# Attention units: scores two ahead, six value buffers, row sums from a ones column, constant matmuls at the start

### What is the reference?

```python
batch, n_heads, seq, head_dim = (4, 8, 576, 64)
...
def _attn_ref(q, k, v) -> np.ndarray:
    B, H, S, D = q.shape
    stride = 32
    scale = 1.0 / np.sqrt(D)
    scores = scale * np.matmul(q, k.transpose(0, 1, 3, 2))
    pos = np.arange(S)
    rel = pos[:, None] - pos[None, :]
    mask_local = (rel >= 0) & (rel < stride)
    mask_strided = (rel >= 0) & (pos[None, :] % stride == pos[:, None] % stride)
    masks = np.stack([mask_local if h < H // 2 else mask_strided for h in range(H)], axis=0)
    scores = np.where(masks[None, :, :, :], scores, -1000000000.0)
    scores = scores - np.max(scores, axis=-1, keepdims=True)
    attn = np.exp(scores)
    attn = attn / (np.sum(attn, axis=-1, keepdims=True) + 1e-09)
    return np.matmul(attn, v).astype(np.float32)
```

### What was edited?

The score products run two units ahead of the probabilities instead of one, the tile transposes eight ahead instead of seven, with three buffers for the masked scores. The values have six buffers, each head with 65 columns, the last of them ones; the product with the values then also holds the sum of each row, and the exponentials no longer add up their rows. Twelve matmuls of a constant run on TensorE ahead of the first wait for data.

```diff
 QKB = 6
+VB = 6
+LEAD = 8
+WARM = 12
+DV = DH + 1
 SCALE = DH ** -0.5
...
         ids_now = c("ids_now", [P, 2, 1], U32)
-        neg_max = c("neg_max", [P, 2, HL])
+        neg_max = c("neg_max", [P, 3, HL])
         sums = c("sums", [P, 2, HL])
...
         qk_in = a("qk_in", [QT, QKB, 2, HL * DH])
-        v_in = a("v_in", [P, 4, HL * DH])
+        v_in = a("v_in", [P, VB, HL, DV])
         x_g = a("x_g", [P, 2 * MTT, D])
...
         w = Region(WORK, END)
-        masked = w("masked", [P, 2, HL, P])
+        masked = w("masked", [P, 3, HL, P])
         probs = w("probs", [P, 2, HL, P])
...
         qk_loaded = [sem(f"qk_loaded{i}") for i in range(QKB)]
-        v_loaded = [sem(f"v_loaded{i}") for i in range(4)]
+        v_loaded = [sem(f"v_loaded{i}") for i in range(VB)]
+        v_ones = sem("v_ones")
         qkT_ready = sem("qkT_ready")
...
         def v_target(n):
...
             j = n % UNITS
-            count = sum(16 * (HL if i >= TILES else 1) for i in range(j % 4, j + 1, 4))
+            count = sum(16 * (HL if i >= TILES else 1) for i in range(j % VB, j + 1, VB))
             return count
...
-        V_BATCH = [sum(16 * (HL if i >= TILES else 1) for i in range(r, UNITS, 4)) for r in range(4)]
+        V_BATCH = [sum(16 * (HL if i >= TILES else 1) for i in range(r, UNITS, VB)) for r in range(VB)]
...
         def unit(j):
...
-        FIRST_TILES = [[0, 1], [2, 3], [4, 5], [6, 7, 8]]
+        FIRST_TILES = [[0, 1], [2, 3], [4, 5, 6], [7, 8, 9]]
...
-                    sp.wait_ge(attn_ready, n - 3)
+                    sp.wait_ge(attn_ready, n - VB + 1)
                 if local:
-                    dst = v_in[:, j % 4, :].rearrange("p (h d) -> p h d", h=HL)
-                    sp.dma_start(dst, rows[0]).then_inc(v_loaded[j % 4], 16)
+                    sp.dma_start(v_in[:, j % VB, :, 0:DH], rows[0]).then_inc(v_loaded[j % VB], 16)
                 else:
                     for h in range(HL):
-                        sp.dma_start(v_in[0:nk, j % 4, h * DH:(h + 1) * DH], rows[h])\
-                          .then_inc(v_loaded[j % 4], 16)
+                        sp.dma_start(v_in[0:nk, j % VB, h, 0:DH], rows[h]).then_inc(v_loaded[j % VB], 16)
...
             def chunk(place, src, before=None):
...
                 load_qk(ONE(0), w, w, wait=False)
-                if w < 3:
+                if w < VB - 1:
                     load_v(ONE(0), w, w, wait=False)
...
                 if not last:
-                    load_v(b_of(3), (j + 3) % UNITS, n0 + 3, wait=not (isinstance(n0, int) and n0 == 0))
+                    load_v(b_of(VB - 1), (j + VB - 1) % UNITS, n0 + VB - 1, wait=not (isinstance(n0, int) and n0 == 0))
...
-            for j in range(1, UNITS - 3):
+            for j in range(1, UNITS - VB + 1):
                 loads(lambda o: ONE(B - 1), (B - 1) * UNITS + j, j, qk=False)
...
             def exps(j, n, first=False):
                 _, _, nq, nk, _ = unit(j)
-                r = j % 2
                 act.wait_ge(max_ready, n + 1)
...
                     act.wait_ge(probsT_ready, n - 1)
-                    act.wait_ge(rinv_ready, n - 1)
                 for ch in range(HL):
-                    head = ch % 2 * 2 + ch // 2
-                    last = act.activation(probs[0:nq, r, ch, 0:nk], masked[0:nq, r, ch, 0:nk], ACT.Exp,
-                                          bias=neg_max[0:nq, r, ch:ch + 1],
-                                          accum_out=sums[0:nq, r, head:head + 1])
+                    last = act.activation(probs[0:nq, j % 2, ch, 0:nk], masked[0:nq, j % 3, ch, 0:nk], ACT.Exp,
+                                          bias=neg_max[0:nq, j % 3, ch:ch + 1])
                 last.then_inc(probs_ready, 1)
...
             def attn_step(n, j, more=True, tile=True):
...
                 if tile:
-                    copy_qkT((j + 7) % UNITS, n + 7, first=isinstance(n, int) and n + 7 < UNITS)
+                    copy_qkT((j + LEAD) % UNITS, n + LEAD, first=isinstance(n, int) and n + LEAD < UNITS)
...
-            for j in range(2, 5):
+            for j in range(2, 4):
                 attn_step(j, j)
             with act.Fori(0, B - 1) as b:
-                for j in range(5, UNITS + 5):
+                for j in range(4, UNITS + 4):
                     n = b * UNITS + j
                     attn_step(n, j % UNITS)
-            for n in range((B - 1) * UNITS + 5, NU):
-                attn_step(n, n % UNITS, more=n + 1 < NU, tile=n + 7 < NU)
+            for n in range((B - 1) * UNITS + 4, NU):
+                attn_step(n, n % UNITS, more=n + 1 < NU, tile=n + LEAD < NU)
...
             def copy_high_x(g0, tt):
...
         def _(dve):
             dve.memset(ones[:, :], 1.0).then_inc(cst_dve, 1)
+            dve.memset(v_in[:, :, :, DH:DV], 1.0).then_inc(v_ones, 1)
             dve.memset(one8[:, :], 1.0).then_inc(cst_dve, 1)
...
-            def mask_max(j, n, first=False):
+            def mask_max(j, n):
                 _, _, nq, nk, mask = unit(j)
+                dve.wait_ge(scores_ready, n + 1)
+                if not (isinstance(n, int) and n < 3):
+                    dve.wait_ge(probs_ready, n - 2)
                 r = j % 2
-                dve.wait_ge(scores_ready, n + 1)
-                if not first:
-                    dve.wait_ge(probs_ready, n - 1)
                 src = ps[0:nq, 2 + 2 * r:4 + 2 * r, :].rearrange("p b (c n) -> p (b c) n", c=2)[:, :, 0:nk]
-                dve.scalar_tensor_tensor(masked[0:nq, r, :, 0:nk], src, SCALE,
+                dve.scalar_tensor_tensor(masked[0:nq, j % 3, :, 0:nk], src, SCALE,
                                          mask[0:nq, 0:nk].unsqueeze(1).to_broadcast([nq, HL, nk]),
...
                 dve.wait_ge(scores_masked, n + 1)
-                dve.tensor_reduce(neg_max[0:nq, r, :], masked[0:nq, r, :, 0:nk], AX.X, ALU.max,
+                dve.tensor_reduce(neg_max[0:nq, j % 3, :], masked[0:nq, j % 3, :, 0:nk], AX.X, ALU.max,
                                   negate=True).then_inc(max_ready, 1)
...
             def copy_probsT(j, n):
...
-            def inverse(j, n):
-                _, _, nq, _, _ = unit(j)
-                r = j % 2
-                dve.wait_ge(probs_ready, n + 1)
-                if not (isinstance(n, int) and n < 2):
-                    dve.wait_ge(attn_copied, n - 1)
-                dve.tensor_scalar(rinv[0:nq, r, :], sums[0:nq, r, :], 1e-9, None, ALU.add).then_inc(sum_ready, 1)
-                dve.wait_ge(sum_ready, n + 1)
-                dve.reciprocal(rinv[0:nq, r, :], rinv[0:nq, r, :]).then_inc(rinv_ready, 1)
             def normalise(j, n):
...
                 dve.wait_ge(attn_ready, n + 1)
+                heads = ps[0:nq, 7, 0:HL * DV].rearrange("p (h d) -> p h d", h=HL)
+                dve.tensor_scalar(sums[0:nq, r, :].unsqueeze(2), heads[:, :, DH:DV], 1e-9, None,
+                                  ALU.add).then_inc(sum_ready, 1)
+                dve.wait_ge(sum_ready, n + 1)
+                dve.reciprocal(rinv[0:nq, r, :], sums[0:nq, r, :]).then_inc(rinv_ready, 1)
                 dve.wait_ge(rinv_ready, n + 1)
...
                     dve.wait_ge(x_stored[r], stores_before(j, n))
-                dve.tensor_tensor(x_out[0:nq, r, :].rearrange("p (h d) -> p h d", h=HL),
-                                  ps[0:nq, 7, 0:HL * DH].rearrange("p (h d) -> p h d", h=HL),
+                dve.tensor_tensor(x_out[0:nq, r, :].rearrange("p (h d) -> p h d", h=HL), heads[:, :, 0:DH],
                                   rinv[0:nq, r, :].unsqueeze(2).to_broadcast([nq, HL, DH]),
...
             def attn_step(n, j, more=True):
                 if more:
-                    mask_max((j + 1) % UNITS, n + 1, first=isinstance(n, int) and n == 0)
-                inverse(j, n)
+                    mask_max((j + 2) % UNITS, n + 2)
                 copy_probsT(j, n)
...
             dve.wait_ge(cst, 4)
-            mask_max(0, 0, first=True)
+            mask_max(0, 0)
+            mask_max(1, 1)
             attn_step(0, 0)
...
             for n in range((B - 1) * UNITS + 3, NU):
-                attn_step(n, n % UNITS, more=n + 1 < NU)
+                attn_step(n, n % UNITS, more=n + 2 < NU)
...
-            def scores(j, n, first=False):
+            def scores(j, n):
                 local, t, nq, nk, _ = unit(j)
...
                 pe.wait_ge(qkT_copied, n - j + (max(t + 1, 2) if local else UNITS))
-                if not first:
+                if not (isinstance(n, int) and n < 2):
...
             def weigh_values(b_off, j, n):
                 _, _, nq, nk, _ = unit(j)
-                pe.wait_ge(v_loaded[j % 4], b_off * V_BATCH[j % 4] + v_target(j))
+                pe.wait_ge(v_loaded[j % VB], b_off * V_BATCH[j % VB] + v_target(j))
                 pe.wait_ge(probsT_copied, n + 1)
...
                     head = ch % 2 * 2 + ch // 2
-                    last = mm_(ps[0:nq, 7, head * DH:(head + 1) * DH], probs_t[0:nk, j % 2, ch, 0:nq],
```

(25 more changed lines are left out.)

### What did one profiled run look like?

How to read it: one execution, slowest core, us unless ns; L and a number is a source line. 1 busy time by engine, 2 the same in 40 slices (tenths; PEclk the granted TensorE clock), 3 DMA queues, 4 the chain that set the end, 5 groups by cost and what they waited for, 6 DMA issues and landing times.

```text
span 1075.7 us, 17989 instructions
## 1 busy us (share of the span) xinstructions
PE 1006.1 (94%) x5702; PEld 891.8 (83%) x5703; DVE 489.5 (46%) x782; ACT 402.6 (37%) x1026; POOL 257.1 (24%) x248
## 2 busy tenths in 40 slices
PE   7889998745999999999998699999999999999998
PEld 6778887634888888888886599999999999999997
DVE  3656669889162462662701463333333333333323
ACT  4545554313555555555544222212212212222111
POOL 1111111628363664666521200000000000000000
PEclk9955555777999999999999699999999999999999
DMA  8454343607342552652610310100000000000000
GB/s 209 103 131 114 97 108 110 204 5 266 125 156 84 189 178 95 198 204 76 195 59 30 98 49 13 38 11 21 29 10 20 29 10 20 29 0 0 30 1 30
DMA packets 95268, 90.73 MB, mean 84 GB/s; under 512 B 66240, under 2 KB 66240, under 8 KB 95232
## 3 DMA queue, kind: packets, MB, share of 16 engines
q1 hardware_dynamic: 84736, 67.68, 20.5%
q0 software_dynamic: 6896, 16.02, 5.0%
q10 hardware_dynamic: 3600, 6.57, 1.6%
HBM read 74.23 MB, written 16.00 MB: 84 GB/s over the span
## 4 chain that ended last, share of the span: by engine, by line
PE 86%; DVE 4%; issue 2%; ACT 2%; POOL 2%; SPq 2%; DMA 1%; ACTq 0%; POOLq 0%; DVEq 0%
PE ps L1580 28%; PE ps L1598 14%; PE ps L1493 13%; PE ps L1477 12%; PE ps L1353 4%; PE ps L1331 3%; PE ps L1510 3%; PE ps L1341 3%; PE ps L1309 2%; PE ps L1458 1%; SPq L379 1%; ACT probs L695 1%; PE ps L1553 1%; PE ps L1405 1%; POOL x_in L575 1%
## 5 line engine op out<-in xcount | busy, mean ns | idle before, releaser
L1580 PE MATMUL ps<-n_t,arena 128*128 (+1 forms) x1728 | 314.9, 337 | 0.9 <-ACT n_t L899 0.9
L1580 PEld LDWEIGHTS ps<-n_t,arena 128*128 128x128 f32 x1728 | 305.2, 189 | 7.4 <-ACT n_t L899 1.0
L1598 PE MATMUL ps<-arena,u_split 128*128 128x512 f32 x648 | 164.9, 399 | 0.9 <-DVE u_split L1242 0.9
L1056 DVE CAST arena<-stage 128x2048 fp32r<-128x2048 f32 x39 | 61.9, 1587 | 191.5 <-PE ps L1493 187.6
L1477 PE MATMUL ps<-arena,x_t 128*128 x600 | 145.8, 399 | 0.8 <-issue 0.8
L1493 PE MATMUL ps<-arena,h_t 128*128 x600 | 144.1, 396 | 1.8 <-ACT h_t L792 1.8
L1598 PEld LDWEIGHTS ps<-arena,u_split 128*128 128x128 f32 x648 | 118.7, 188 | 24.1 <-ACT u_split L883 1.3
L1235 DVE TENSOR_TENSOR act_u<-act_u,ps 128x384 f32<-128x384 f32 x72 | 40.0, 555 | 209.7 <-ACT act_u L872 209.3
L1477 PEld LDWEIGHTS ps<-arena,x_t 128*128 128x128 f32 x600 | 112.9, 192 | 24.0 <-issue 1.0
L1493 PEld LDWEIGHTS ps<-arena,h_t 128*128 128x128 f32 x600 | 112.0, 190 | 24.4 <-issue 1.9
L595 POOL TENSOR_TENSOR h_split<-h_raw,h_split 128x512 fp32r<-128x512 f32 x50 | 83.7, 1674 | 139.1 <-ACT h_split L782 138.0
(11 more groups left out here) (160 smaller groups left out, 1082.3 us busy)
## 6 DMA issues: line engine op xcount, KB each, us to landing
stage<-in_moe_w_dram SPq DMA_DIRECT2D x32, 1024.0 KB, 5.1
y_slots<-y_out ACTq DMA_DIRECT2D x25, 256.5 KB, 2.8
qk_in<-in_q_dram SPq DMA_DIRECT2D x48, 96.0 KB, 2.4
qk_in<-in_k_dram SPq DMA_DIRECT2D x48, 96.0 KB, 2.5
x_g<-x_rows SPq DMA_DIRECT2D x18, 256.0 KB, 2.9
out_dram<-o_buf SPq DMA_DIRECT2D x18, 256.0 KB, 2.1
v_in<-in_v_dram SPq DMA_DIRECT2D x24, 128.0 KB
stage<-in_moe_w_gate_dram SPq DMA_DIRECT2D x3, 1024.0 KB, 5.0
```

The costliest lines, as they stand in the source:

```text
L1056: dve.tensor_copy(high, stage[:, place, :]).then_inc(high_ready, 1)
L1580: last = mm_(ps[:, 2 * n + j % 2, 0:MT], arena[:, col:col + P], rows, start=cc == 0 and i == 0, stop=cc == KD - 1 and i == 2)
L1598: last = mm_(ps[:, 4 + t, :], u_split[:, j % 2, pa, t * P:(t + 1) * P], arena[:, at + pb * CH:at + pb * CH + 512], start=j == 0 and i == 0 ...
```

### How fast was the old version?

| what | value |
|---|---|
| time, median of 3 runs | 1076.09 us (1074.77 to 1076.3) |
| profiled execution: its span | 1075.7 us |
| TensorE busy over the span | 1006.1 us (94%) |
| VectorE, ScalarE, GpSimd busy | 489.5, 402.6, 257.1 us |
| attention units in the trace | from 5.5 us to about 196 us |
| granted TensorE clock, 75 to 200 us | 0.50 |
| granted TensorE clock, 215 to 225 us | 1.00 |

### What did the forecast say?

The prediction took attention as bound by TensorE for most of the time, at its lower clock. Terms of 13 less 1 us, plus some luck with the clock, gave about 15 us gained: 1061 us, range 1045 to 1070.

### Did it help?

Change in run time: +0.2%.

The changed kernel takes 1078.04 us (median of 14 runs, 1075.73 to 1080.31); beside it the kernel before takes 1075.82 us (14 runs). The ratio is 1.002, 95% interval 1.001 to 1.0029: about 2 us slower, where 15 us faster had been forecast. The profiled execution of the changed kernel has a span of 1076.8 us.

The account below looks back on a forecast made before the run.

Parts of the forecast that it names:

- TensorE loses 3.6 us once a batch: In attention, TensorE waits for ScalarE's copy of the last strided tile; most should go, 9 us for the last three waits.
- The first batch would end 2 to 3 us sooner: First attention batch: it ends by its value loads, which now stand two tile loads earlier in the queue; 2 to 3 us.
- The deeper lead hides about 2 us of VectorE's weight splitting: End of attention, where VectorE also splits weights: the deeper lead hides perhaps 2 us.
- The 65th column costs at most 1 us: Value products: row sums as a 65th column cost at most 1 us; ScalarE's dropped accumulator reads lie off the path.
- At the full clock the kernel before starves on the load queue: Attention, 38 to 42 us: TensorE starves, 1.78 us busy out of 4; four strided value loads take about 3 us to issue.
- The constant matmuls cost nothing and their clock does not last: Kernel start: they run before the data come, cost nothing; the clock they raise was doubted to outlast the next starving stretch.
- If the clock stayed high: Attention: the load queue would become the limit, some 36 us a batch against 45, and the time near 1046 us.
- The forecast's way to a slower kernel: Attention: full clock moves to the start, where loads cannot follow; later units run low, waits change place: 1080 us; slower 0.05.

### Why was the prediction wrong?

The forecast was 1061 us, about 15 us faster; the kernel measured 1078.04 us against 1075.82 us, ratio 1.002 (1.001 to 1.0029).

**The main cause.** The changed kernel asks for its tiles one step sooner than the load queue brings them, and stops where the kernel before does not. Two loads of expert weights, 1 MB each, stand in the one load queue ahead of the q/k tile of unit 11. The load of that tile took 9.44 us from issue to landing, and TensorE waited up to 7.1 us for it, in the step of unit 3. The kernel before asks for the tile in the step of unit 4 and finds it there. With the two weight loads moved behind the first batch the changed kernel took 1070.4 us (ratio 0.9938, 0.9917 to 0.9959), 5.6 us faster than the kernel before beside it (1076.03 us), and none of its waits up to 60 us was for a load; the kernel before with the same move stayed at 1076.15 us (0.9999). So the change has a gain of its own, and the place of the weights in the queue took it. Which part of the change gives it was not run, and how much of the 5.6 us is the clock is not parted: the runs with the weights moved differ by their mean clock (1073.65 us at 0.889, 1064.65 us at 0.912), and in the profiled run, with a low clock from 13.5 us on, the last unit comes 1.7 us and the end 3.4 us sooner than in the kernel before with the same move.

The 7.1 us are not the loss itself. With the constant matmuls left out TensorE came to that tile at the low clock, its waits for loads behind the first tile were 2.9 us in all up to 60 us, and the kernel took 1078.39 us: the tile was copied at 29.0 us there, at 29.7 us with them. The lead that the full clock had given was handed back in the wait. What counts is when the tile lands and which unit's step stands behind it; with the weights moved it was copied at 27.2 us, and the tile of unit 18 at 53.5 instead of 58.2 us.

The Trainium skill, "DMA: Bandwidth & Descriptors", section on queues, rings and completion order, says that each DMA engine consumes the descriptors of a queue in ring order. The trace agrees: the two weight loads, issued at 17.09 and 17.57 us, took 10.5 us to land (median of the two), the small tile issued behind them at 19.25 us landed at 28.69 us, and the engines were 98% busy at 347 GB/s between 20 and 25 us.

**Why it ended slower and not merely equal.** At the tile of unit 11 a lead of 1.6 us (unit 2) turns into a lag of 3.2 us (unit 3), because unit 3 now stands behind that tile. At the tile of unit 18, which both kernels transpose at 58 us, it happens again: the changed one holds the tile eight units ahead and so is in the step of unit 10, the one before in that of unit 11. From there TensorE is busy almost without a gap at the same pace in both (68 records between 80 and 90 us), and the lag stays: the output of unit 11 comes 4.2 us later (65.8 against 61.6 us), that of unit 37 3.6 us later, the last one 2.0 us later. With scores one unit and tiles seven units ahead again, and all else of the change kept, the kernel took 1075.86 us, with four value buffers put back alone 1076.4 us. Both point at this lag, and their traces have unit 11 ready at 63.0 and 62.3 us; but the intervals (0.996 to 1.0012, and 0.9993 to 1.0032) touch that of the changed kernel, so for these 2 us the traces show more than the times do.

**Step by step.**

- TensorE loses 3.6 us once a batch while it waits for the copy of the last strided tile, 9 us to gain in three batches. This is the step that failed first, and the term that was most mis-sized. The forecast took a gap between two lines of the chain of waits for idle time of TensorE. The chain had only gone over to VectorE and ScalarE; TensorE did three groups of matmuls in that time (probabilities, values, tile) and stood idle for 0.93 us. The list of waits had the right size: 4.2 us in four waits before, 2.6 us after, so 1.6 us gained and not 9; in the last three batches 3.2 us before and 1.9 us after.
- The first batch would end 2 to 3 us sooner because its values stand earlier in the queue. The sign was wrong: unit 11 came 4.2 us later. No wait for values is left in the changed kernel, but waits for q/k tiles stand in their place. Whatever moves forward in one queue pushes something back: the loads of two strided units' values now stand ahead of the q/k tile of unit 18. With four value buffers that tile came at 54.7 us, with six at 58.2 us. The weight loads ahead of the tile of unit 11 were not in the sum at all.
- The deeper lead hides about 2 us of VectorE's weight splitting at the end. The lag did shrink from 3.8 us at unit 39 to 2.0 us at the last unit, which is the expected size; but a kernel that works two units ahead also has less left to do in its last steps, and no run tells the two apart.
- The 65th column costs at most 1 us. This held: a value matmul took 354 ns before and 355 ns after. ScalarE lost 35.8 us of accumulator reads, which were off the path, as said.
- At the full clock the kernel before starves on the load queue. That is half of it: between 42 and 50 us its TensorE waited 1.46 us for values and 1.44 us for ScalarE's exponentials.
- The constant matmuls cost nothing and their clock does not last. This held: the clock was full from 5 to 25 us and low until 206 us, and without them the kernel took 1078.39 us.
- "If the clock stayed high", near 1046 us. Not seen in the changed kernel. With one load for a strided unit's values one run in four took 1045.88 us at a mean clock of 0.926, the others 1074 to 1077 us at 0.89. Why that run was faster stays open; it has no trace, and that its time meets the forecast's figure shows nothing of the reason.

The forecast's way to a slower kernel, that the full clock moves to where loads cannot follow and the waits change place, describes what the trace shows, but was priced as the unlikely case. One part of it does not hold: moving the full clock cost nothing, since with the constant matmuls left out the kernel took the same time, in a profiled run with no full clock in attention too (1077.71 us).

### What carries over to other kernels?

A gap between two pieces of one engine in the chain of waits is not idle time of that engine: before a wait is counted as a gain, read the engine's own list of waits or its timeline over the gap. When an order of work reaches further ahead, look up which load it will then be waiting for and what stands ahead of that load in its queue; a large load that held up nobody in the old order can take the whole gain, and moving it can be worth more than the change alone (here the move gave the changed kernel 7.6 us, and the change without it cost 2.2 us). In a queue that is full at the start, a deeper prefetch of one operand is a later arrival of another.

### What did the runs show of the hardware that was not expected?

- The clock column of a window is 1.00 ahead of the first recorded clock event, whatever the real clock. Of 29 runs of the kernel before, 19 had a mean clock of 0.975 to 0.979 (the traces that have such a mean show no event before 202 us), and their median is 1075.7 us; four with 0.905 to 0.908, like the profiled one, took 1073.89 to 1077.22 us, one with 0.892 took 1075.82 us. The five with 0.928 to 0.952 were the fastest, 1069.7 to 1072.97 us; what they did differently is not shown, as none of them has a trace. The number of matmul records in a window tells the clock: 66 to 69 in 10 us at 1.2 GHz, 54 in 5 us at 2.4 GHz.
- Work without a gap did not raise the clock: in the kernel before TensorE's chain runs from 77.92 to 119.76 us without a wait, and the granted clock stayed at 0.50 (1.2 GHz) until 203 us. It rose 39.6 us into the run, after a stretch with the same kinds of matmuls, and fell at 49.8 us after 1.78 us of work in 4.
- Two loads of 1 MB held back a 96 KB tile behind them in the queue: 9.44 us to land, against 2.87 us for the k tile issued at 6.16 us in the same run.
